# Five raw weight slots in the first MLP of a fused attention and two-MLP kernel, with the weight loads re-ordered

**Profiler page.** One profiled execution on the slowest core, in us unless ns is written; L12 is line 12 of the kernel. 1 busy time (PEld: TensorE's weight loads), 2 busy tenths in 40 slices (PEclk: granted clock), 3 DMA queues, 4 the chain that ended last, 5 costly groups with the idle time before them and its releaser, 6 DMA issues.

```text
span 979.5 us, 24238 instructions
## 1 busy us (share of the span) xinstructions
PE 967.3 (99%) x9620; PEld 792.4 (81%) x9620; DVE 664.2 (68%) x1381; ACT 623.6 (64%) x1287; POOL 370.4 (38%) x659
## 2 busy tenths in 40 slices
PE   7999999999999999999999999999999999999998
PEld 6777778888888888888888888888888888888887
DVE  7887776666666666666653437877777777777776
ACT  8756555454544454555445658878777777787775
POOL 9887687666666676666501430000000000000000
PEclk7999999999999999999999999999999999999999
DMA  5353322212212121111004330000000000000000
GB/s 156 92 143 111 111 65 79 54 51 59 79 47 57 52 78 46 46 47 62 15 8 165 97 126 33 33 1 33 33 33 32 1 32 0 0 32 0 33 1 33
DMA packets 22533, 53.25 MB, mean 54 GB/s; under 512 B 4992, under 2 KB 11040, under 8 KB 22432
## 3 DMA queue, kind: packets, MB, share of 16 engines
q1 hardware_dynamic: 20560, 42.66, 14.8%
q10 hardware_dynamic: 1872, 9.18, 2.3%
HBM read 40.12 MB, written 9.44 MB: 51 GB/s over the span
## 4 chain that ended last, share of the span: by engine, by line
PE 97%; DVE 2%; issue 1%; ACT 0%; DVEq 0%; ACTq 0%
PE acc L1134 41%; PE hid L1118 29%; PE lev L1118 10%; PE lev L1185 8%; PE tok L1208 2%; PE tok L1202 2%; PE tok L1159 1%; PE acc L1092 1%; PE hid L1185 1%; DVE scores L651 1%; PE acc L1248 1%; DVE w_lo L733 0%; DVE hid L739 0%; PE acc L1332 0%; DVE power L611 0%
## 5 line engine op out<-in xcount | busy, mean ns | idle before, releaser
L1118 PE MATMUL hid<-x_parts,w_hi 128*128 128x512 f32 x864 | 289.7, 390 | 0.0
L1134 PE MATMUL acc<-g_hi,w_hi 128*128 128x512 f32 x573 | 230.4, 402 | 0.0
L1134 PE MATMUL acc<-g_hi,w_lo 128*128 128x512 f32 x573 | 224.3, 391 | 0.0
L1118 PEld LDWEIGHTS hid<-x_parts,w_hi 128*128 128x128 f32 x864 | 162.1, 188 | 34.8 <-issue 0.7
L651 DVE COPY_PREDICATED scores<-mask,lev 64x128 f32<-64x128 int8 x430 | 153.7, 358 | 31.9 <-ACT scores L941 19.6
L1118 PE MATMUL hid<-x_parts,w_lo 128*128 128x512 f32 x432 | 168.2, 389 | 0.0
L1134 PE MATMUL acc<-g_lo,w_hi 128*128 128x512 f32 x573 | 161.4, 390 | 0.0
L994 ACT ACTIVATE relu_neg<-hid 128x512 f32<-128x512 f32 x96 | 57.3, 596 | 156.8 <-PE hid L1118 154.8
L739 DVE SCALAR_TENSOR_TENSOR hid<-relu_neg,neg_slope,hid 128x512 f32<-128x512 f32 x96 | 72.5, 755 | 124.6 <-ACT hid L995 124.1
L1134 PEld LDWEIGHTS acc<-g_hi,w_hi 128*128 128x128 f32 x573 | 107.9, 188 | 23.7 <-issue 0.2
L1134 PEld LDWEIGHTS acc<-g_lo,w_hi 128*128 128x128 f32 x573 | 107.7, 188 | 23.0
(11 more groups left out here) (122 smaller groups left out, 1362.9 us busy)
## 6 DMA issues: line engine op xcount, KB each, us to landing
w_raw<-weights SPq DMA_DIRECT2D x32, 384.0 KB, 3.4
arena<-rk_t SPq DMA_DIRECT2D x48, 192.0 KB, 3.4
arena<-rkv SPq DMA_DIRECT2D x19, 384.0 KB, 3.2
arena<-rkv SPq DMA_DIRECT2D x29, 192.0 KB, 2.6
x_dram<-result ACTq DMA_DIRECT2D x6, 768.0 KB, 3.4
arena<-x_dram SPq DMA_DIRECT2D x6, 768.0 KB, 4.4
out<-result ACTq DMA_DIRECT2D x5, 768.0 KB, 3.3
x_parts<-y SPq DMA_DIRECT2D x138, 16.0 KB, 1.8
```

Of the source, the lines that this page charges most:

```text
L1118: last = nc.tensor.matmul(to[:, 0:TILE], w[:, j, kt * P:(kt + 1) * P], x[:, par, kt], start=x is x_hi and w is w_hi and kt == 0, stop=x is ...
L1134: last = nc.tensor.matmul(acc[d][:, 0:TILE], w[:, j, cols], g[:, j % RING], start=j == 0 and g is g_hi and w is w_hi, stop=j == STEPS - 1 ...
```

**Timings so far.**

| what | before |
|---|---|
| median of 3 (lowest to highest) | 983.54 us (982.27 to 986.27) |
| profiled execution: time, span | 981.2 us, 979.5 us |
| TensorE busy, share of the span | 967.3 us, 99% |
| VectorE, ScalarE, GpSimd busy | 68%, 64%, 38% |
| chain that ended last | TensorE 97%, VectorE 2%, issue 1% |
| GpSimd L494, split of slot 0, start at 53.65 us | 1.81 us |
| GpSimd idle after it, until `attend_last` ended | 2.47 us |
| VectorE L339 (keys of unit 9), L733 (split of slot 1), from 58.88 us | 1.26 us, 1.21 us |
| VectorE before L667 (start 58.40 us) | idle 1.28 us |
| load of slots, ScalarE's split waiting for it | 1.68, 2.43, 0.94 and 0.72 us before slots 9, 11, 13 and 15 |

**Reference program.**

```python
for t in range(S):
    cur = np.einsum('bhd,bhe->bhde', u[None] * kt, vt)
    y[:, :, t] = np.einsum('bhd,bhde->bhe', rt, state + cur)
    state = w[None, :, :, None] * state + np.einsum('bhd,bhe->bhde', kt, vt)
x = y as (3072, 384)
h = x @ w_in;  g = np.maximum(h, 0.0) + alpha * np.minimum(h, 0.0);  x = g @ w_out
h = x @ w_in2; g = h * np.tanh(log1p(exp(h)));                       out = g @ w_out2
```

**Change tried.** The first MLP's loads use five raw places in turn, the second MLP's three as before. Places 3 and 4 are the memory of `result`, which the attention's padded operands (`v_padded`, `state_padded`, `state_decay`) use until `attend_last` has run, and `copy_out` from the second tile on. Loads of slots 3 to 7 now stand ahead of chunk 6's transfers, and each later slot is loaded at the place where the slot two before it was. The rest of slot 1 is made by GpSimd, no longer by VectorE. The keys of unit 9 are made by VectorE one unit sooner, before the scores of unit 8 are picked.

```diff
+SPARE = 2
-        raw_in = [sem(f"raw_in{i}") for i in range(RAW)]
+        raw_in = [sem(f"raw_in{i}") for i in range(RAW + SPARE)]
...
-        pool_slots = (0, 6, 10, 14, *range(STEPS, 2 * STEPS - len(last_slots)))
+        pool_slots = (0, 1, 6, 10, 14, *range(STEPS, 2 * STEPS - len(last_slots)))
+
+        def raw_place(i):
+
+            return i % (RAW + SPARE) if i < STEPS else (i - STEPS) % RAW
+
+        def raw_buffer(i):
+
+            spare = result.rearrange("p k n -> p (k n)")
+            place = raw_place(i)
+            return w_raw[:, place] if place < RAW else spare[:, (place - RAW) * SLOT:(place - RAW + 1) * SLOT]
+
+        def raw_users(i):
+
+            return [k for k in range(i) if raw_place(k) == raw_place(i)]
...
             def load_weights(i):
-                if i >= RAW:
-                    lo_split_reached(sp, i - RAW)
-                sp.dma_start(w_raw[:, i % RAW], weights[i]).then_inc(raw_in[i % RAW], 16)
+                if raw_users(i):
+                    lo_split_reached(sp, raw_users(i)[-1])
+                elif raw_place(i) >= RAW:
+                    sp.wait_ge(av_done, PER_CHUNK * CHUNKS_PER_TILE)
+                sp.dma_start(raw_buffer(i), weights[i]).then_inc(raw_in[raw_place(i)], 16)
...
-            load_weights(3)
-            for i in (4, 5):
+            for i in range(RAW, RAW + SPARE + 3):
                 load_weights(i)
 
-            weights_at = {6: ((6, 7), (8,)), 7: ((9, 10), (11, 12)), 8: ((13, 14), (15,))}
+            weights_at = {6: ((8, 9), (10,)), 7: ((11, 12), (13, 14)), 8: ((15,), ())}
...
                 split_lo(0)
+                split_lo(1)
                 rows_for_state(CHUNKS_PER_TILE, CHUNKS_PER_TILE % 2, 0)
...
-                    if 0 < v < FIRST - PER_CHUNK:
+                    if 0 < v < FIRST - 1:
                         keys_of(c + 1, x)
...
                 x_lo_part(LAST, 0, LAST, token_bank(0, LAST))
-                keys_of(CHUNKS_PER_TILE, 1)
-                split_lo(1)
                 sum_diagonal(by_token, by_token % 2)
...
             def split_hi(i):
 
-                act.wait_ge(raw_in[i % RAW], 16 * (i // RAW + 1))
+                act.wait_ge(raw_in[raw_place(i)], 16 * (len(raw_users(i)) + 1))
```

More of the change, by code:

```diff
@@ L493, in split_lo @@
                 pool.wait_ge(whi_done, i + 1)
-                nc.gpsimd.tensor_tensor(w_lo[:, i % STEPS], w_raw[:, i % RAW], w_hi[:, i % STEPS].bitcast(F32),
+                nc.gpsimd.tensor_tensor(w_lo[:, i % STEPS], raw_buffer(i), w_hi[:, i % STEPS].bitcast(F32),
                                         ALU.subtract).then_inc(wlo_pool, 1)
@@ L732, in split_lo @@
                 dve.wait_ge(whi_done, i + 1)
-                nc.vector.tensor_tensor(w_lo[:, i % STEPS], w_raw[:, i % RAW], w_hi[:, i % STEPS].bitcast(F32),
+                nc.vector.tensor_tensor(w_lo[:, i % STEPS], raw_buffer(i), w_hi[:, i % STEPS].bitcast(F32),
                                         ALU.subtract).then_inc(wlo_dve, 1)
@@ L873, in split_hi @@
             def split_hi(i):
-                act.wait_ge(raw_in[i % RAW], 16 * (i // RAW + 1))
+                act.wait_ge(raw_in[raw_place(i)], 16 * (len(raw_users(i)) + 1))
                 if i >= STEPS:
                     act.wait_ge(down_done, (TILES - 1) * STEPS + i - STEPS + 1)
-                nc.scalar.activation(w_hi[:, i % STEPS], w_raw[:, i % RAW], ACT.Copy).then_inc(whi_done, 1)
+                nc.scalar.activation(w_hi[:, i % STEPS], raw_buffer(i), ACT.Copy).then_inc(whi_done, 1)
             def hi_part(s, j):
```

**Predicted.** The prediction took TensorE, busy for 99% of the span, to bound the kernel. It summed 1.18 + 1.7 + 0.94 = 3.8 us off 983.54 us to forecast 979.7 us, with a range of 977.0 to 983.0 us.

**After the run.**

| | before | after |
|---|---|---|
| median (lowest to highest), 8 executions each | 983.14 us (980.02 to 986.27) | 978.18 us (977.49 to 980.57) |
| profiled execution: time, span | 981.2, 979.5 us | 980.29, 978.5 us |
| TensorE busy in the span | 967.3 us | 966.0 us |
| first weight load of the first MLP | 58.4 us | 60.7 us |
| first `copy_out` of a tile | 163.4 us | 161.7 us |

The account below looks back on a forecast made before the run.

Parts of the forecast that it names:

- Only what TensorE loses in the first tile can be won: Whole kernel: TensorE is busy for 99% of the span, so only its losses around the first MLP's first tile can go.
- The first hole, 1.18 us: TensorE before an attend in the first MLP's first tile: removing ScalarE's 1.68 us stall before slot 9 wins 1.18 us.
- the clock behind it, 1.7 us: TensorE at 100 to 110 us: granted clock 0.83 costs about 1.7 us more; it should then stay up.
- The second hole shrinks by the wait before slot 13, 0.94 of 1.02 us: TensorE before a later attend in that tile: removing ScalarE's stall before slot 13 wins 0.94 of 1.02 us.
- The other parts are off the path: GpSimd's split of slot 1 (about 1.8 us) and VectorE's sooner keys (1.26 us) fit idle gaps of 2.47 and 1.28 us.
- The case foreseen for a slower kernel: Keys and split delay the first MLP some 1.5 us, a new hole's clock drop costs 1.7: about 986.5 us; chance 0.06.
- With five places every slot is asked for some 10 us ahead: First MLP's weight loads: five places let each slot be requested two slots sooner, some 10 us before its split, ending stalls.
- The sum, 3.8 us: Total gain: first hole 1.18, its clock drop 1.7 and second hole 0.94 us, taken from 983.54 us.

**Why the prediction was right, and what it mis-sized.**

The main cause of the gain is that ScalarE no longer waits for raw weight slots in the first MLP's first tile. Those waits (1.68, 2.43, 0.94 and 0.72 us before slots 9, 11, 13 and 15) delayed ScalarE's score copies, thereby VectorE's pick and state update, and thereby two attends on TensorE. With the loads of the change alone, and nothing moved between VectorE and GpSimd, the kernel took 978.27 us beside 982.37 us for the kernel before, as fast as with the whole change (978.18 us against 983.14 us before).

- *Only what TensorE loses in the first tile can be won.* Right. From the first `copy_out` to the last one both kernels take 757.4 us; the stretch before it shrank from 105.0 to 101.0 us.
- *The first hole, 1.18 us, and the clock behind it, 1.7 us, go with the wait before slot 9.* Right in the mechanism of the hole, and right in size for the profiled execution: putting the load of slot 9 alone back to its late place brought back a wait of 1.57 us, a hole of 1.09 us, a granted clock of 0.85 where it had been 1.00, and 3.2 us of time. As a term of its own the clock was wrong. By their mean granted clock 34 of 51 executions of the kernel before had no fall, and they took as long as the others (medians 982.6 and 982.5 us); with slot 9 alone late it was 6 of 12, at 981.3 and 981.4 us. So a wait of 1.6 us on ScalarE costs about 3 us with the fall or without. Where the clock doesn't fall, the loss must lie elsewhere; in the one profile that shows such a case it lies in more and longer holes (4.69 us idle and none by the clock, against 2.83 and 1.7 us in the kernel before). The Trainium skill, page "TensorE: Matmul & The Clock Gate", Part 1, says that the clock gate has a half and a full level and that recent activity decides between them; the trace agrees with the levels, with matmuls 0.43 us apart at the low one and 0.23 us at the high one.
- *The second hole shrinks by the wait before slot 13, 0.94 of 1.02 us.* Here the size was about right and the step was not. With slot 13 alone late ScalarE waited 1.83 us and TensorE only 0.30 us. With three places and slot 11 no longer late, but slots 9 and 13 still late by 1.40 and 0.98 us, the second hole was gone. It was made by the waits together: VectorE's state update has 1.68 us in hand there after the change, and the waits had to use that up first.
- *The other parts are off the path.* Right. The kernel before with only GpSimd's split of slot 1 and the sooner keys took 982.31 us beside 982.37 us, ratio 0.9997 (0.9989 to 1.0006). They fit into the idle time as expected, with 0.73 and 0.20 us left over. The case foreseen for a slower kernel, in which they push the first MLP back and a new hole comes, did not arise. (Its end was given as 986.5 us; its own terms, 1.5 and 1.7 us on 983.54, add up to 986.7.)
- *With five places every slot is asked for some 10 us ahead.* Right in effect (12.2 us for slot 13, 13.4 for slot 11, 19 for slot 9), but it gave all credit to the places. Five places with the old order took 982.88 us beside 982.37 us; a sooner order with three places took 981.34 us beside 982.89 us (ratio 0.9991, interval 0.9977 to 1.0004). Only both together gave the gain. The kernel before had two locks on slot 9: its place came free at 88.95 us, and the transfers ahead of it were issued by 88.50 us, while ScalarE wanted the data at 93.73 - 1.68 = 92.05 us. That the order alone keeps it late is shown by the kernel with five places in the old order, where the place was free from 73.0 us on and the load was issued at 88.91 us, 0.06 us sooner than in the kernel before. That the place alone would do so is read from the 88.95 us and was not tested for slot 9; the kernel with three places moved only slots 11 and 12.
- *The sum, 3.8 us.* It came out, in part by luck: 1.7 us of it is a fall of the clock that most executions of the kernel before don't have, and which in them is replaced by a loss of the same size. The trace shows 4.0 and the timing 4.4 us, with an interval of about 3.2 to 5.6 us (0.0033 and 0.0057 of 983). The predicted 979.7 us is 1.5 us above the measured 978.18 us. The trace accounts for 0.2 us of that; about 0.4 us is the kernel before, whose median is 983.14 us over eight executions instead of 983.54 us over three. The rest, 0.9 us, is within the interval and not explained.

What stays open is when the clock falls. It fell behind the first hole in four profiles (holes of 1.18, 1.09, 0.93 and 0.78 us), each time some 2 to 3 us behind the hole's end, while the 104 small matmuls of the next score ran (48x64 weights, some 2 us in all) or right after them. The same small matmuls without a hole ahead of them, in the kernel after, were not followed by a fall. Nor was the first hole in the kernel with five places and the old order, with 1.28 us there and 0.70 us before it, nor the second hole of any kernel (up to 1.65 us). So the hole's length by itself does not decide, and the mean clocks say that one and the same kernel goes both ways. Open is also where the 3.2 us of the kernel with slot 9 alone late lie in its executions without a fall: its one profile has the fall, and only 1.09 us of hole.

**What to carry to other kernels.**

A prefetch has two locks, the free buffer and the place of its issue in the program of the engine that issues it. Read from the trace when each opens; here they opened within 0.5 us of each other for the slot that mattered, and five places without the sooner order won nothing. A wait of a helper engine costs only what exceeds the slack up to the next hand-over, so waits add up before they show: price a set of waits by the hole that they end in, not one by one. Don't add a fall of the clock seen in one profile as a fixed price: look at the mean clock of all executions first. Here a hole of about 1.1 us came with a loss of about 3 us, but the executions without the fall lost as much. Where executions differ in an early stage, compare traces from a landmark behind it.

**What the runs showed of the hardware.**

A hole of 0.78 us in TensorE, followed by some 2 us of small matmuls, came with 1.7 us of loss by the clock in its profile, as much as a hole of 1.18 us did. And a hole of 1.65 us was followed by none. By the mean granted clock of whole executions, the same kernel has the fall in some and not in others (at most 17 of 51 for the kernel before), and its time is the same. The Trainium skill, page "TensorE: Matmul & The Clock Gate", Part 1, says that the number of matmuls at the low clock varies from run to run of one kernel; these means agree, though each kernel here has only one profile in which the matmuls themselves can be counted. The start of the program also differs between kernels that have the same code up to there: the first MLP began at 60.7, 59.0 and 59.7 us in the kernel after and in the two that differ from it only by one later load (slot 9, slot 13).
